# First stage of the Fourier folds as accumulating loads issued by GpSimd

### Which function is being tuned?

```python
def _attn_ref(x):                       # x: 8 x 3072 x 256, float32
    X = np.fft.fft(x, axis=1)
    X = np.fft.fft(X, axis=2)
    return X.real.astype(np.float32)

def _moe_ref(x, w_gate, w1, w2):        # 24576 tokens, 8 experts, 256 -> 1024 -> 256
    logits = x @ w_gate
    expert_idx = np.argmax(logits, axis=1)
    ...
    for e in range(E):
        h = np.maximum(x[mask] @ w1[e], 0.0)
        out[mask] = gate_w[mask, None] * (h @ w2[e])

def reference(x, ...):                  # Fourier stage, then two expert layers
    return _moe2_ref(x=_moe_ref(x=_attn_ref(x).reshape(8 * 3072, 256), ...), ...)
```

### Which lines change?

The host now lays x out twice, one copy with features 1 to 128 and one with their mirrors (features 255 down to 128, and the sequence rows exchanged in pairs). SyncE loads the first copy, 1.5 MB a batch, into one of two places; GpSimd then issues a DMA that loads the second copy and adds it to the first on the way. VectorE takes the sum and the difference of the two sequence halves of the result as the first step, so 8 operations a batch are left of 16. For batch 0 the loads are in two halves; the sums of batches 1 to 3 are issued ahead of the first scatter (that of batch 1 ahead of an operation that the start of VectorE waits for), those of batches 4 to 7 in the middle of the scatters of batches 0 to 3. The cosine and sine tables now follow batch 1's first copy in SyncE's queue. The loop of the scatters is unrolled.

```diff
+    rows = idx.reshape(2, 2, P, NC)
+    direct = x[:, rows, 1:P + 1].transpose(0, 3, 1, 2, 4, 5)
+    mirror = x[:, rows[:, ::-1], D - 1:P - 1:-1].transpose(0, 3, 1, 2, 4, 5)
...
-    xin = carve([P, 2, 2 * NC, D])
-    sides = carve([P, 2, 2, 2, NC * P])
+    xin = carve([P, 2, 2, 2 * NC * P])
+    sides = carve([P, 2, 2, NC * P])
...
+            def load_x(b):
+
+                if b > 1:
+                    sp.wait_ge(sm["fold"], FOLDS * (b - 2) + 2)
+                sp.dma_start(xin[:, b % 2], a["x_direct"][b]).then_inc(x_here(b)[0], 16)
...
-            load_x(0, 1)
+            first_x(1)
+            load_x(1)
             for cl in (0, 1, 2, 3):
                 sp.dma_start(ctab[cl], a[f"c_t{cl}"]).then_inc(sm[f"tabs{cl}"], 16)
-            next_x(1, 0)
-            next_x(1, 1)
+            load_x(2)
...
+            def sum_x(b):
+
+                pool.wait_ge(*x_here(b))
+                nc.gpsimd.dma_start(xin[:, b % 2], a["x_mirror"][b], accum_op=ALU.add, max_dma_last_dim=4 * 2 * NC * P).then_inc(sm[f"x_sum{b % 2}"], 16)
+
+            for h in range(2):
+                pool.wait_ge(sm[f"x_first{h}"], 16)
+                nc.gpsimd.dma_start(xin[:, 0, h], a["x_mirror"][0, :, h], accum_op=ALU.add, max_dma_last_dim=4 * 2 * NC * P).then_inc(sm[f"x_sum_first{h}"], 16)
+            sum_x(1)
             pool.wait_ge(sm["initact"], 1)
             nc.gpsimd.tensor_tensor(embn[:, 1:2], embn[:, 0:1], small[0:E, 28:29], ALU.pow).then_inc(sm["initpool"], 1)
...
                 for c in range(NT):
+                    if c == NT // 2 and b + 4 < B:
+                        sum_x(b + 4)
                     wait_alone(pool, sm["pool_passed"], sm["row_built"], ROWSTEP * b + c // 4 + 1 + 2 * c + 2)
...
-            with pool.Fori(0, B // 2) as j:
-                scatter(2 * j, 0)
-                scatter(2 * j + 1, 1)
+            sum_x(2)
+            sum_x(3)
+            for b in range(B):
+                scatter(b, b % 2)
...
-                if i < 4:
-                    h, odd = i // 2, i % 2
...
-                        last = v.tensor_tensor(sides[:, odd, h, s].rearrange("p (c d) -> p c d", d=P), xs[:, :, 1:P + 1],
-                                               xs[:, :, D - 1:P - 1:-1], ALU.subtract if odd else ALU.add)
...
+                if i < 2:
+                    dve.wait_ge(*x_summed(b, i))
+                    if b:
+                        dve.wait_ge(sm["fold"], FOLDS * b)
+                    for q in range(2):
+                        last = v.tensor_tensor(sides[:, q, i], xin[:, b % 2, i, 0:NC * P], xin[:, b % 2, i, NC * P:],
+                                               ALU.subtract if q else ALU.add)
```

More of the change, by code:

```diff
@@ L67 @@
 RING = 8
+FOLDS = 4
 PREP = (7, 0, 1, 2, 3, 4, 5, 6)
@@ L138, in laid_out @@
     idx = np.stack([n, N - n, N // 2 + n, N // 2 - n])
-    fold = x[:, idx.reshape(2, 2, P, NC)].transpose(0, 1, 3, 2, 4, 5)
+    rows = idx.reshape(2, 2, P, NC)
+    direct = x[:, rows, 1:P + 1].transpose(0, 3, 1, 2, 4, 5)
+    mirror = x[:, rows[:, ::-1], D - 1:P - 1:-1].transpose(0, 3, 1, 2, 4, 5)
     d = 1 + np.arange(P)
@@ L142, in laid_out @@
     return {
-        "x_fold": np.ascontiguousarray(fold).reshape(B, 2, P, 2 * NC * D),
+        "x_direct": np.ascontiguousarray(direct).reshape(B, P, 2, 2 * NC * P),
+        "x_mirror": np.ascontiguousarray(mirror).reshape(B, P, 2, 2 * NC * P),
         "x_d0": np.ascontiguousarray(x[:, idx, 0].transpose(2, 1, 3, 0)).reshape(P, 4 * NC * B),
@@ L366, in fft_phase @@
         "consts", "tabs0", "tabs1", "tabs2", "tabs3", "small_in", "bias_in", "zero_rows", "init", "initpe", "initact",
-        "initpool", "x_in0", "x_in1", "fold", "s_done", "ev_done", "g_done", "d_done", "ab_done",
+        "initpool", "x_first0", "x_first1", "x_in0", "x_in1", "x_sum_first0", "x_sum_first1", "x_sum0", "x_sum1", "fold", "s_done", "ev_done", "g_done", "d_done", "ab_done",
         *(f"w_in{q}_{p}" for q in range(2) for p in sorted(set(STAGE))), "w2t_in", "w_sumsq", "w_all", "corr", "w_scale", "w_hi0", "w_hi1", "w_lo",
@@ L383, in w_in, with x_here, x_summed @@
         return sm[f"w_in{q}_{STAGE[i]}"], 32 * STAGE[:i + 1].count(STAGE[i])
+    def x_here(b):
+        return sm[f"x_in{b % 2}"], 16 * (b // 2 + b % 2)
+    def x_summed(b, h):
+        return (sm[f"x_sum{b % 2}"], 16 * (b // 2 + b % 2)) if b else (sm[f"x_sum_first{h}"], 16)
     def place_free(eng, i):
@@ L388, in place_free @@
         if e == 0:
-            eng.wait_ge(sm["fold"], 8 * (B - 1) + 4)
+            eng.wait_ge(sm["fold"], FOLDS * (B - 1) + 2)
         elif e < 3:
-            eng.wait_ge(sm["fold"], 8 * B)
+            eng.wait_ge(sm["fold"], FOLDS * B)
         elif e < 6:
@@ L412, in one, with first_x @@
                 return t[bass.ds(b, 1)] if not isinstance(b, int) else t[b:b + 1]
-            def load_x(b, h):
-                sp.dma_start(xin[:, h].rearrange("p c d -> p (c d)"),
-                             one(a["x_fold"], b)[:, h].rearrange("b p c -> (b p) c")).then_inc(sm[f"x_in{h}"], 16)
+            def first_x(h):
+                sp.dma_start(xin[:, 0, h], a["x_direct"][0, :, h]).then_inc(sm[f"x_first{h}"], 16)
+            def load_x(b):
+                if b > 1:
+                    sp.wait_ge(sm["fold"], FOLDS * (b - 2) + 2)
+                sp.dma_start(xin[:, b % 2], a["x_direct"][b]).then_inc(x_here(b)[0], 16)
             def load_w(i, q):
@@ L424, in load_w @@
                 elif STAGE[i] == "own2":
-                    sp.wait_ge(sm["fold"], 8 * B)
+                    sp.wait_ge(sm["fold"], FOLDS * B)
                 elif STAGE[i] in ("own4", "own5"):
@@ L437, in load_w2t @@
                 sp.dma_start(w2t[:].rearrange("p k f -> p (k f)"), a["w2_turned"][PREP[i], r]).then_inc(sm["w2t_in"], 16)
[L439 to L444, removed]
+            first_x(0)
             for t, n in ((small, "c_small"), (ident, "c_ident"), (ids, "c_ids"), (oob, "c_oob")):
@@ L470, in _ @@
                              zrow[:].unsqueeze(1).to_broadcast([P, 2, ROW])).then_inc(sm["zero_rows"], 16)
-            next_x(2, 0)
-            next_x(2, 1)
+            load_x(3)
             for b in range(1, B - 1):
-                if b + 2 < B:
-                    next_x(b + 2, 0)
-                    next_x(b + 2, 1)
+                if b + 3 < B:
+                    load_x(b + 3)
                 load_w2t(b - 1, 1)
@@ L769, in fold @@
             def fold(b, i):
-                if i < 4:
-                    h, odd = i // 2, i % 2
[L774 to L779, removed]
-                        last = v.tensor_tensor(sides[:, odd, h, s].rearrange("p (c d) -> p c d", d=P), xs[:, :, 1:P + 1],
-                                               xs[:, :, D - 1:P - 1:-1], ALU.subtract if odd else ALU.add)
[L782 to L789, removed]
-                else:
-                    j = i - 6
-                    dve.wait_ge(sm["fold"], 8 * b + 6)
+                j = i - 2
+                if i < 2:
[5 more added lines that the diff above has]
+                                               ALU.subtract if q else ALU.add)
+                else:
+                    dve.wait_ge(sm["fold"], FOLDS * b + 2)
                     for q in range(2):
-                        last = v.tensor_tensor(folds[:, 2 * j + q].rearrange("p c d -> p (c d)"), sides[:, q, 0, 0],
-                                               sides[:, q, 1, 0], ALU.subtract if j else ALU.add)
-                    last.then_inc(sm["fold"], 1)
+                        last = v.tensor_tensor(folds[:, 2 * j + q].rearrange("p c d -> p (c d)"), sides[:, q, 0],
+                                               sides[:, q, 1], ALU.subtract if j else ALU.add)
+                last.then_inc(sm["fold"], 1)
             def spectrum(b, cl):
@@ L966, in batch @@
                     ahead(0)
-                    ahead(1)
                     spectrum(b, 2)
                     feature_0_turned()
-                    for i in range(2, 7):
-                        ahead(i)
-                else:
-                    for i in range(4):
-                        ahead(i)
+                    ahead(1)
+                    ahead(2)
+                else:
+                    ahead(0)
+                    ahead(1)
                     spectrum(b, 0)
@@ L977, in batch @@
                         ext_columns(b - 2)
-                    ahead(4)
-                    ahead(5)
                     largest(b - 1, opp)
                     spectrum(b, 1)
-                    ahead(6)
+                    ahead(2)
                     route_first(b - 1, opp)
@@ L988, in batch @@
                 spectrum(b, 3)
-                ahead(7)
+                ahead(3)
                 if prep is not None:
@@ L997, in _ @@
             start()
-            for i in range(2, 8):
+            for i in range(2, FOLDS):
                 fold(0, i)
@@ L1079, in unit @@
                 if u % 4 == 0:
-                    pe.wait_ge(sm["fold"], 8 * b + 7 + cl // 2)
```

(9 more changed lines are left out.)

### Where does the old version spend its time?

How to read it: one execution, slowest core, us unless ns; L and a number is a source line. 1 busy time by engine, 2 the same in 40 slices (tenths; PEclk the granted TensorE clock), 3 DMA queues, 4 the chain that set the end, 5 groups by cost and what they waited for, 6 DMA issues and landing times. The chain is left out here.

```text
span 2759.6 us, 78967 instructions
## 1 busy us (share of the span) xinstructions
PE 2579.4 (93%) x21956; PEld 2229.1 (81%) x21957; DVE 1637.1 (59%) x5489; ACT 1140.4 (41%) x2732; POOL 751.5 (27%) x715
## 2 busy tenths in 40 slices
PE   7989629999999999999999969999999999999997
PEld 4666418888888888888888859888888888888886
DVE  7888656777777777777778733333333333333332
ACT  1545654545454545454545423333333333333332
POOL 0577752222222222222222201111111111111111
PEclk9999759999999999999999989999999999999999
DMA  6564741222222222222223621111111111111110
GB/s 256 190 243 172 257 149 46 79 76 77 76 77 74 77 73 77 76 77 75 77 74 101 235 78 51 45 50 49 46 48 50 46 49 47 46 47 51 43 48 17
DMA packets 97749, 243.00 MB, mean 88 GB/s; under 512 B 17469, under 2 KB 40009, under 8 KB 90960
## 3 DMA queue, kind: packets, MB, share of 16 engines
q1 hardware_dynamic: 65184, 147.86, 17.3%
q0 software_dynamic: 29040, 75.94, 7.6%
q10 hardware_dynamic: 3392, 17.84, 1.8%
HBM read 144.14 MB, written 101.24 MB: 89 GB/s over the span
## 5 line engine op out<-in xcount | busy, mean ns | idle before, releaser
L1413 PE MATMUL m_y_ps<-wall,m_h 128*128 x9888 | 1133.1, 275 | 13.3 <-ACT m_h L1490 7.8
L1389 PE MATMUL m_h_ps<-m_xT,wall 128*128 128x256 f16 x9888 | 1116.5, 273 | 6.7 <-issue 3.4
L1413 PEld LDWEIGHTS m_y_ps<-wall,m_h 128*128 128x128 f16 x9888 | 960.7, 98 | 149.7 <-issue 20.4
L1389 PEld LDWEIGHTS m_h_ps<-m_xT,wall 128*128 x9888 | 968.7, 98 | 122.3 <-issue 7.9
L1490 ACT ACTIVATE m_h<-m_h_ps 128x512 f16<-128x512 f32 x824 | 486.3, 598 | 877.5 <-PE m_h_ps L1389 875.5
L1616 DVE SCALAR_TENSOR_TENSOR m_h<-m_h_ps,m_h 128x512 f16<-128x512 f32 x824 | 550.4, 688 | 373.3 <-ACT m_h L1490 361.3
L1792 POOL DMA_INDIRECT rows<-m_xout,m_dest x206 | 234.0, 1136 | 856.4 <-DVE m_xout L1700 823.1
L1792 POOL DMA_INDIRECT out<-m_xout,m_dest x206 | 200.4, 973 | 951.5 <-ACT m_xout L1498 918.1
L516 POOL DMA_INDIRECT rows<-rowbuf,dest x192 | 236.5, 1232 | 136.8 <-ACT rowbuf L559 86.8
L1509 ACT ACTIVATE m_sq<-m_y_ps 128x256 f32<-128x256 f32 x206 | 77.2, 380 | 377.3 <-PE m_y_ps L1413 377.3
L1498 ACT ACTIVATE m_xout<-m_y_ps,m_sc 128x256 f32<-128x256 f32 x412 | 172.5, 472 | 102.7 <-DVE m_sc L1652 91.6
(11 more groups left out here) (222 smaller groups left out, 1714.1 us busy)
## 6 DMA issues: line engine op xcount, KB each, us to landing
m_xin<-rows SPq DMA_DIRECT2D x206, 258.0 KB, 2.7
wall<-in_x_fold SPq DMA_DIRECT2D x16, 1536.0 KB, 8.7
m_wf<-in_moe_w SPq DMA_DIRECT2D x32, 512.0 KB, 5.9
w_parts<-m_wparts SPq DMA_DIRECT2D x16, 1024.0 KB, 8.8
wall<-w_parts ACTq DMA_DIRECT2D x16, 1024.0 KB, 4.9
wall<-in_moe_w SPq DMA_DIRECT2D x28, 512.0 KB, 6.6
w2t<-in_w_turned SPq DMA_DIRECT2D x16, 512.0 KB
rows<-zrow SPq DMA_DIRECT2D x14, 258.0 KB, 5.4
```

What stands on the lines that cost most here:

```text
L1389: last = t.matmul(h_ps[:, f // 2, f % 2, :], w[:, wp, c, f * P:(f + 1) * P], xT[:, par, xp, c, :], start=(n == 0), stop=(n == 3 * KC - 1))
L1413: last = t.matmul(y_ps[:, r, 0:cols], h[:, par, hp, f, r * P:(r + 1) * P], w[:, wp, f, 0:cols], start=(n == 0), stop=(n == 3 * FC - 1))
```

### How fast was the old version?

| What | Value |
| --- | --- |
| median of three runs | 2764.64 us |
| profiled execution, its own time | 2761.43 us |
| its span | 2759.6 us |
| TensorE busy, 0 to 40 / 40 to 80 us | 20.85 / 38.98 us |
| VectorE busy, 0 to 40 / 40 to 80 us | 22.49 / 36.74 us |
| GpSimd busy in the scatters, 120 to 180 / 180 to 240 / 240 to 300 us | 48.17 (38 of them) / 46.80 (42) / 47.35 (42) us |
| bytes moved, 0 to 40 us | 329 GB/s, DMA engines 88% busy |
| folds L780, L787, L794 | 64 of 952, 32 of 948, 32 of 949 ns |
| row groups (L554) waiting for scatters to land, 30 to 320 us | 46.3 us in 7 waits |
| scatter, from issue to landing | 2.4 to 9.4 us, median 4.1 us |

### Faster or slower?

Run time stayed within half a per cent, up by 0.30%.

The changed kernel takes 2771.64 us (median of 7 runs, 2769.88 to 2772.71) against 2763.41 us for the kernel before on the same chip; the ratio is 1.0030, its 95% interval 1.0019 to 1.0041. That is 8.2 us slower. The profiled execution took 2771.32 us, its span is 2769.3 us.

A forecast was written before the change was run, and what follows sets the result against it. GpSimd's queue of 192 scatters was taken to end the Fourier stage: 10 us gained, 8 + 1 paid, start zero, about 1 us faster, 3 with smoother batches; predicted 2762 us, range 2747 to 2780.

The forecast's parts named there:

- the start, set at zero, give or take 4 us: Start of the Fourier stage: folds 7 us shorter, against sums behind loads, VectorE waiting for GpSimd and later tables; net zero.
- The wait through GpSimd's queue: Start of the Fourier stage: VectorE's start now waits for GpSimd; counted within zero, give or take 4 us.
- TensorE busy 39 of 40 us: After transforms begin at 29.1 us, TensorE is almost always busy, so the first scatter moves with that start.
- from smoother batches: Some time regained, no place given, taking the forecast from about 1 us faster to 3 us faster.
- Half the folds give 10 us back to the scatters: GpSimd's scatter chain: folds after 90 us cost it some 20 us; half of them gone returns 10 us.
- The four sums in the chain: Four accumulating loads inside GpSimd's scatter chain: 1.5 to 2.5 us each with the gap, 6 to 10 us, 8 summed.
- the shared queue: Accumulating loads share the scatters' queue; the ring holds work for over 10 us, so only 1 us added.
- The net of the chain: GpSimd's scatter chain: 10 us gained by fewer folds, 8 + 1 us paid, so about 1 us faster.
- The strongest way to the other side: Accumulation well below plain rate delays tables by 10 us at the start, holds scatters behind sums: 2785 us; slower: 0.30.

### Why was the prediction wrong?

**Main cause.** The change is slower because it delays its own start. TensorE's sequence transforms begin at 45.2 us instead of 29.1, the first scatter at 100.3 instead of 90.2, and GpSimd's row of scatters, which sets the end of the Fourier stage, moves with it. What delays them is VectorE's start operations, some 4 us of small operations on which TensorE's first matmuls wait: they now stand behind the wait for batch 0's second half. With these operations alone moved back ahead of that wait, the transforms began at 36.7 us, the first scatter came at 91.8, and the kernel took 2764.9 us instead of 2771.6, against 2764.1 us for the kernel before.

**The step that failed: the start, set at zero, give or take 4 us.** The prediction saw that a sum now follows a load and that VectorE's start waits for GpSimd, set 7 us of shorter folds against that, and called it even. It did not go through VectorE's program line by line: the same call, the second fold of batch 0, needed the first half before and the second half after, and the start operations stand behind it. This put two loads one after the other (7.7 us and 11.5 us) ahead of TensorE's first 9 us of work, which earlier had been done while other loads and folds ran. The transforms moved by 16.1 us, four times the bound that was given. The wait through GpSimd's queue, which the prediction did name, was not the one that counted: GpSimd's start operation was done at 24.1 us, and VectorE came to the start operations at 32.3.

**TensorE busy 39 of 40 us, so the first scatter moves with the transforms.** This failed as well, and in the change's favour. From the first transforms to the first scatter the kernel before takes 61.1 us; the changed kernel, the one with the start moved back, the one without the addition, and the kernel before with half of its folds left out all take 55.0 to 55.1. So 16.1 us of delay became 10.1. (With batch 0 loaded without accumulation it was 61.5 us, with a wait of 8.0 us for batch 1's sum in it.) In the kernel before, VectorE was the tighter engine: between these two lines of its timeline it has no idle time, and the rows of the first scatter wait for what it ends at 88.1 us.

```profile
42.77 0.55 DVE L756 COPY rowbuf<-d_ps 8x384 f32<-8x384 f32 x1 [2.89 <-PE d_ps L1065]
...
88.94 0.56 DVE L809 TENSOR_TENSOR gt<-evs,s_ps 128x384 f32<-128x384 f32 x1 [0.86 <-PE s_ps L1089]
```

In the changed kernel VectorE waits for TensorE several times in that stretch, the longest like this:

```profile
83.26 0.56 DVE L819 TENSOR_TENSOR gt<-evs,s_ps 128x385 f32<-128x385 f32 x1 [4.26 <-PE s_ps L1096]
```

Not all of these 6.0 us (61.1 less 55.1) are VectorE's. The first 24 matmuls of the transforms took 9.68 us before and 8.03 after, at a granted clock of 0.83 (29 to 39 us, a mean over the levels of 1.2 and 2.4 GHz) and 1.00 (45 to 54 us, the upper level), so some 1.7 us are the clock. Why it fell is not shown: TensorE had been idle for 2.4 us before these matmuls, but with the start moved back it was idle for 3.0 us before them and was granted 1.00. A TensorE that is busy 39 of 40 us is no proof that TensorE is the limit. The prediction also counted 2 us "from smoother batches" without a row; these 6.0 us are the nearest that the runs show.

**Half the folds give 10 us back to the scatters: right.** They took 10.3 us less, and 11.7 us less when half the folds were left out of the kernel before with all loads plain. The row that said so, 1.43 us under folds and 0.97 otherwise, was the right one. The Trainium skill, GPSIMD Engine Reference, section Specifications, says that GpSimd's SBUF interfaces are shared with VectorE and contended by instructions with two SBUF inputs; the folds have two, and these traces agree, with 1.43 us for 0.97. The Trainium skill, SBUF — State Buffer, section SBUF: two separate sides, states that whichever of the two starts first has the shared pair for its whole instruction while the other waits, for a VectorE operation with two SBUF inputs only against a GpSimd operation that reads SBUF. The trace fits that: under back-to-back folds the scatters start every 1.73 to 1.74 us, the time of two folds (eight take 7.03 us), as if each scatter waited for a fold to end. No run isolates the lock itself.

**The four sums in the chain, 8 us, and 1 us for the shared queue: too dear.** They took 1.35 us each, 5.4 us, with no further gap. Scatters landed after 4.5 us in the median instead of 4.1, and the chain's idle time did not grow. The net of the chain was 5.6 us gained, where 1 was forecast.

**The strongest way to the other side, slow accumulation that makes the tables late and holds the scatters: half of it happened.** Accumulation was slower: leaving the addition out of all second loads brought the transforms 5.1 us forward, so its price counts at the start, as one link in that chain. The tables landed later too, 24.4 us after their issue in the median instead of 12.5, but nothing waited for them in the changed kernel, and the scatters were not held. So the slow accumulation that was named is in the loss, but not by the tables or the scatters.

That the measured time still lies between 2747 and 2780 us is partly luck: the loss at the start was far larger than allowed for, and two terms that were too dear or missing, the sums and the first two batches, took part of it back.

The sum by the two profiles: 10.1 us lost at the start, 5.6 gained in the chain, 1.5 lost between the last scatter and the first expert layer: 6.0 us. The rest, some 2 us of the 8.2 between the medians (3.7 of the 9.7 between the profiled executions), lies in the expert layers, which the change leaves as they were but for their list of semaphores. The 1.5 us appear in all four kernels with the new code (14.1 to 14.2 us for 12.7) and not with half the folds left out of the old one. What they and the last 2 us are was not isolated and stays open; the unrolled loop of the scatters was not tested by itself. It matters for what could be gained: with batch 0 loaded without accumulation the first expert layer began 3.7 us earlier than before the change, and the kernel took 2762.7 us, which is not clear of the 2764.1 us of the kernel before.

### What carries over to other kernels?

When a change alters what a step needs, look at what stands behind that step in the same engine's program: an operation that hardly waited can come to stand behind the latest load, and move an engine that the diff does not touch. An addition moved into a second load makes the two loads serial, which cost VectorE no wait here once the pipeline ran (it waited for none of the sums of batches 1 to 7), and was paid in full at the start; the first batch deserves its own way. Where an indirect gain is expected, price it by leaving the work out: with half the folds left out and nothing put in, the kernel before took 16.3 us less, an estimate of the most that the change could have brought.

### What was not expected of the hardware?

An accumulating load of 768 KB, issued by GpSimd into SBUF while other loads ran, landed after 9.8 and 11.5 us in one execution, and the same load without the addition after 7.0 and 9.2 us. Its issue on GpSimd took 0.92 to 1.10 us with the addition and 0.58 to 0.70 without; for 1.5 MB in the middle of the scatters it was 1.34 to 1.35 against 0.77 to 0.78 us.
